# Expert loop: the transposes of x and of h put together, x evicted by two engines

## The diff under test

Layer 2 of tile t - 1 now runs right behind layer 1 of tile t, and the transposes of x follow it, right ahead of those of h. The transposed x lies in two PSUM banks; ScalarE evicts one half and VectorE the other. Layer 1 waits for weights first and for x last. VectorE evicts the transposed h ahead of scaling y. TensorE waits once for `early_y_saved`, since one of the banks was that of an early tile.

```diff
--- before.py
+++ after.py
@@ -1003,10 +1003,10 @@
 
     psum = ctx.enter_context(nc.psum_tensor("psum2", [P, 8, BANK], F32))
     rows_ps, rest_ps = psum[:, 0:2, :], psum[:, 2, :]
-    row_tails = [rest_ps[:, 0:TAIL], psum[:, 7, 0:TAIL]]
+    row_tails = [rest_ps[:, 0:TAIL], psum[:, 6, 0:TAIL]]
     small_ps, start_ps, tok_ps = rest_ps[:, TAIL:TAIL + 2], rest_ps[:, TAIL + 2:TAIL + 3], rest_ps[:, P:2 * P]
     head_ps, table_ps = psum[:, 0, :], psum[:, 1, :]
-    h_ps, hT_ps, xT_ps, y_ps = psum[:, 0:2, :], psum[:, 2:4, :], psum[:, 4, :], psum[:, 5, :]
+    h_ps, hT_ps, xT_ps, y_ps = psum[:, 0:2, :], psum[:, 2:4, :], [psum[:, 4, :], psum[:, 7, :]], psum[:, 5, :]
     early_h_ps = [psum[:, 3:5, :], psum[:, 5:7, :]]
     early_hT_ps = [psum[:, 3:5, :], psum[:, 5:7, :]]
     early_xT_ps, early_y_ps = [psum[:, 7, :], psum[:, 5, :]], [psum[:, 7, :], psum[:, 6, :]]
@@ -1022,7 +1022,7 @@
     w_loaded = [[sem(f"w_loaded{i}{n}") for n in ("even", "odd")] for i in range(WSLOTS)]
     w_ready, y_done = sem("w_ready"), sem("y_done")
     gathered, scattered = sem("gathered"), sem("scattered")
-    xT_full, xT_saved = sem("xT_full"), sem("xT_saved")
+    xT_full, xT_saved_a, xT_saved_b = sem("xT_full"), sem("xT_saved_a"), sem("xT_saved_b")
     h_full, h_saved_a, h_saved_b = sem("h_full"), sem("h_saved_a"), sem("h_saved_b")
     hT_full, hT_saved_a, hT_saved_b = sem("hT_full"), sem("hT_saved_a"), sem("hT_saved_b")
     y_saved = sem("y_saved")
@@ -1165,6 +1165,10 @@
             act.wait_ge(h_full, 2 * t + 1)
             nc.scalar.activation(h[:, 0:HALF], h_ps[:, 0, :], ACT.Relu).then_inc(h_saved_a, 1)
 
+        def save_x(t):
+            act.wait_ge(xT_full, t + 1)
+            nc.scalar.activation(xgT[:, 0:DC // 2, :].rearrange("p c d -> p (c d)"), xT_ps[0][:, 0:2 * P], ACT.Copy).then_inc(xT_saved_a, 1)
+
         def save_hT(t):
             act.wait_ge(hT_full, t + 1)
             nc.scalar.activation(hT[:, 0:4, :].rearrange("p c d -> p (c d)"), hT_ps[:, 0, :], ACT.Copy).then_inc(hT_saved_a, 1)
@@ -1184,10 +1188,16 @@
         act.wait_ge(plan_ready, 1)
         count = tile_count(act)
         copy_second1(0, first=True)
-        with act.Fori(0, SLOTS) as t:
+        save_x(0)
+        save_h(0)
+        copy_second1(1)
+        save_x(1)
+        save_hT(0)
+        with act.Fori(1, SLOTS) as t:
             with act.If(t < count):
                 save_h(t)
                 copy_second1(t + 1)
+                save_x(t + 1)
                 save_hT(t)
 
 
@@ -1277,13 +1287,14 @@
         def transpose_x(t):
             pe.wait_ge(gathered, 16 * (t + 1))
             for c in range(DC):
-                last = nc.tensor.transpose(xT_ps[:, c * P:(c + 1) * P], xg[:, c * P:(c + 1) * P], ident[:])
+                last = nc.tensor.transpose(xT_ps[c // 2][:, c % 2 * P:(c % 2 + 1) * P], xg[:, c * P:(c + 1) * P], ident[:])
             last.then_inc(xT_full, 1)
 
         def layer1(t, expert):
-            pe.wait_ge(xT_saved, t + 1)
             pe.wait_ge(w_ready, expert + 1)
             pe.wait_ge(second1_ready, t + 1)
+            pe.wait_ge(xT_saved_a, t + 1)
+            pe.wait_ge(xT_saved_b, t + 1)
             for half in range(2):
                 for c in range(DC):
                     at = c * FF + half * HALF
@@ -1341,6 +1352,7 @@
         pe.wait_ge(plan_ready, 1)
         count = tile_count(pe)
         now, _ = experts_of(0)
+        pe.wait_ge(early_y_saved, 1)
         transpose_x(0)
         early_layer2(1, 2, 4)
         layer1(0, now)
@@ -1351,8 +1363,8 @@
             with pe.If(t < count):
                 now, before = experts_of(t)
                 layer1(t, now)
+                layer2(t - 1, before)
                 transpose_x(t + 1)
-                layer2(t - 1, before)
                 transpose_h(t)
         _, before = experts_of(count)
         layer2(tile_count(pe, less=1), before)
@@ -1474,7 +1486,7 @@
 
         def save_x(t):
             dve.wait_ge(xT_full, t + 1)
-            nc.vector.tensor_copy(xgT[:].rearrange("p c d -> p (c d)"), xT_ps[:, :]).then_inc(xT_saved, 1)
+            nc.vector.tensor_copy(xgT[:, DC // 2:DC, :].rearrange("p c d -> p (c d)"), xT_ps[1][:, 0:2 * P]).then_inc(xT_saved_b, 1)
 
         def save_h(t):
             dve.wait_ge(h_full, 2 * t + 2)
@@ -1523,8 +1535,8 @@
             with dve.If(t < count):
                 save_h(t)
                 save_x(t + 1)
+                save_hT(t)
                 save_y(t - 1)
-                save_hT(t)
                 copy_second2(t)
         save_y(tile_count(dve, less=1))
 
```

## The program it belongs to

```python
q_pool = q.reshape(B, H, S // 2, 2, D).mean(axis=3)      # 4, 8, 576, 64
attn = softmax(scale * q_pool @ k.T)                     # 1152 keys
x = (attn @ v).transpose(0, 2, 1, 3).reshape(4, 576, 512)
for b in range(B):
    prev_e = -1
    for s in range(S):
        fresh_e = int(np.argmax(logits[b, s]))
        e = fresh_e if s == 0 or local_gate[b, s] < 0.5 else prev_e
        prev_e = e
        h = np.maximum(x[b, s] @ w1[e], 0.0)             # w1: 8, 512, 1024
        out[b, s] = p[e] * (h @ w2[e])                   # w2: 8, 1024, 512
```

## Baseline

| | |
|---|---|
| time, median of 3 | 881.99 us (877.86 to 883.65) |
| profiled execution, its time | 879.23 us |
| its span | 877.4 us |
| TensorE busy | 838.7 us (96%) |
| VectorE, ScalarE, GpSimd busy | 476.8, 398.0, 337.8 us |
| granted TensorE clock, mean | 0.982 |
| from 631.90 to 700.00 us: TensorE busy, granted clock | 68.10 us of 68.10, 1.00 |
| from one turn of the loop to the next (609.23 to 624.88 us) | 15.65 us |
| from one matmul pair to the next within a layer | 0.43 us |
| from the last pair of a layer to the first transpose | 0.53 us |
| VectorE, layer 2 weights copied for tile 0 (L1502) | 588.99 to 591.35 us |
| VectorE, y scaled (L1491), mean | 751 ns |

### Profiler output for the unedited kernel

One profiled execution on the slowest core, in us unless ns is written; L12 is line 12 of the kernel. 1 busy time (PEld: TensorE's weight loads), 2 busy tenths in 40 slices (PEclk: granted clock), 3 DMA queues, 4 the chain that ended last, 5 costly groups with the idle time before them and its releaser, 6 DMA issues. The chain is left out here.

```text
span 877.4 us, 14406 instructions
## 1 busy us (share of the span) xinstructions
PE 838.7 (96%) x5390; PEld 535.7 (61%) x5391; DVE 476.8 (54%) x668; ACT 398.0 (45%) x570; POOL 337.8 (38%) x327
## 2 busy tenths in 40 slices
PE   4899999999999999999999998898999999999995
PEld 4687887887878787778787764432333333333331
DVE  4577676675767759779776554522233242332422
ACT  1556565655655655555566551322322323223230
POOL 6663573375366347347338210011212222122211
PEclk7899999999999999999999999989999999999999
DMA  9623524434352385455751016737424376000100
GB/s 212 167 61 97 143 68 114 118 105 102 99 135 69 96 84 136 110 126 163 212 117 42 7 39 246 278 100 235 155 96 133 130 232 213 26 31 30 36 24 18
DMA packets 55368, 100.93 MB, mean 115 GB/s; under 512 B 28629, under 2 KB 28629, under 8 KB 55320
## 3 DMA queue, kind: packets, MB, share of 16 engines
q1 hardware_dynamic: 51752, 90.03, 38.1%
q0 software_dynamic: 3568, 10.23, 3.4%
HBM read 90.78 MB, written 9.99 MB: 115 GB/s over the span
## 5 line engine op out<-in xcount | busy, mean ns | idle before, releaser
L840 DVE TENSOR_REDUCE negmax<-psum 128x1 f32<-128x1152 f32 x144 | 195.3, 1357 | 104.9 <-PE psum L518 88.2
L658 ACT ACTIVATE probs<-psum,negmax 128x1152 f32<-128x1152 f32 x128 | 156.6, 1223 | 71.2 <-DVE negmax L840 67.1
L518 PE MATMUL psum<-kstack,qstack 128*128 128x384 f32 x768 | 170.7, 359 | 10.1 <-DVE kstack L407 6.4
L543 PE MATMUL psum<-ident,probs 128*128 128x128 f32 x1152 | 160.6, 275 | 5.9 <-ACT probs L658 2.8
L543 PEld LDWEIGHTS psum<-ident,probs 128*128 128x128 f32 x1152 | 133.5, 142 | 19.6 <-issue 6.3
L518 PEld LDWEIGHTS psum<-kstack,qstack 128*128 128x128 f32 x768 | 132.1, 194 | 17.0 <-ACT probs L658 10.4
L1309 PE MATMUL psum<-wbuf,shared 128*64 x288 | 130.5, 607 | 3.8 <-DVE second L1502 3.8
L1311 PE MATMUL psum<-second,shared 128*64 128x512 f32 x288 | 130.5, 607 | 0.0
L1290 PE MATMUL psum<-wbuf,xgT 128*64 x288 | 127.9, 597 | 0.3 <-issue 0.3
L653 ACT ACTIVATE pT<-psum 128x512 f32<-128x512 f32 x160 | 95.2, 595 | 72.5 <-PE psum L543 71.3
L1292 PE MATMUL psum<-second,xgT 128*64 128x512 f32 x288 | 127.9, 597 | 0.0
(11 more groups left out here) (238 smaller groups left out, 992.0 us busy)
## 6 DMA issues: line engine op xcount, KB each, us to landing
wbuf<-in_w SPq DMA_DIRECT2D x64, 512.0 KB, 4.8
qraw<-in_q_t SPq DMA_DIRECT2D x64, 288.0 KB, 5.1
kraw<-in_k_t SPq DMA_DIRECT2D x64, 288.0 KB, 6.5
vraw<-in_v_t SPq DMA_DIRECT2D x16, 576.0 KB
x_rows<-x_out SPq DMA_DIRECT2D x32, 128.0 KB
second<-in_w SPq DMA_DIRECT2D x8, 512.0 KB, 7.3
x_rows<-x_out SPq DMA_DIRECT2D x32, 16.0 KB
early_x<-x_rows,src_now POOLq DMA_INDIRECT x19, 3.5
```

The lines of the kernel that those rows point to most:

```text
L518: last = nc.tensor.matmul(dst[:, third, 0:THIRD], qstack[p % 2][:, part, tile_cols(side, i)], kstack[p % 2][:, side, third * THIRD:(third ...
L543: last = nc.tensor.transpose(dst[:, i * P:(i + 1) * P], probs[side][:, i, c * P:(c + 1) * P], ident[:])
L658: nc.scalar.activation(probs[side][:, i, :].rearrange("p (a b) -> p a b", a=3), slot(f, i)[:, :, 0:THIRD], ACT.Exp, bias=negmax[:, p % 2, ...
L840: nc.vector.tensor_reduce(negmax[:, p % 2, col:col + 1], slot(f, i)[:, :, 0:THIRD], AX.XY, ALU.max, negate=True).then_inc(max_ready, 1)
```

## Forecast, written ahead of the run

TensorE was taken to have no idle time in the expert loop, leaving starts, ends and switches. Minus 3.9, 1.7, 4.3 and 0.2, plus 0.7, made minus 9.4 us: 872.5 us expected, between 867 and 878.

## Timing with the edit

The kernel now needs 1.4% less time.

The changed kernel takes 868.3 us (median; 868.04 to 872.55), the kernel before 882.39 us (877.86 to 883.65) in the same comparison: a ratio of 0.986, with a 95% interval of 0.981 to 0.991. The range of 867 to 878 us held the time, and the time moved the way that was forecast.

A forecast was written before the change was run, and what follows sets the result against it.

The forecast's parts named there:

- The start: TensorE's wait for the gather of tile 2, covered by layer 2 of tile 0: minus 3.9 us, clock minus 1.7 us.
- The loop: One switch of two between layers and transposes left per tile: 0.15 to 0.30 us, estimate 0.25, 17 tiles, minus 4.3 us.
- Layer 1 does not wait for x: In the loop, the eviction of x in halves ends while h is transposed, so layer 1 need not wait for it.
- Ahead of the loop: Before the expert loop, the eviction of x in halves saves 0.2 us.
- The end: At the last layer 2, scaling y (0.75 us) stands between hT and VectorE's weight copy: plus 0.7 us.
- The rival: Layer 2 behind layer 1 finds hT or weights late: 0.6 us in 17 tiles, about 887 us; no separate chance given.

## Review

### Why the prediction was right, and which sizes in it were off

The prediction gave 872.5 us, in a range of 867 to 878, by five terms: 3.9 us for a wait at the start, 1.7 for the low clock behind it, 4.3 for the turns of the loop, 0.2 ahead of the loop, and 0.7 lost at the end. The kernel takes 868.3 us.

**Main cause.** Two things, both from the order of TensorE's work. Layer 2 of tile 0 covers the wait for the gather of tile 2: with that one turn put back in the old order a wait of 4.17 us and the low clock came back, the turn took 21.38 us instead of 15.35, and the kernel 874.2 us instead of 868.3. And a turn has one pair of switches between layer matmuls and transposes fewer: with the transposes of x moved inside layer 2, which adds a pair and changes no wait and no eviction, the turn went from 15.34 to 15.64 us and the kernel took 874.6 us. With all parts but the order it took 883.4 us against 882.0 before: nothing. But the second thing needs the other parts: with the order alone (875.3 us) the wait was gone and the turn stayed at 15.69 us.

**The start** was said to give 3.9 us of wait and 1.7 us of low clock, since the gather does not move. Right: the turn of tile 1 fell from 21.27 to 15.35 us, 5.92 us. Of these 0.30 are the turn's own, so 5.6 us are the wait and the clock. In the trace before, the four steps after the wait took 3.38 us, about 0.85 us each, the lower of the clock's two levels (1.2 GHz), against 0.43 us at 2.4 GHz; in the trace after that stretch runs at the upper level throughout. The Trainium skill, TensorE: Matmul & The Clock Gate, under "Loop structure matters more than you think", has TensorE go cold in a loop that waits for a DMA between matmuls; this trace agrees for the one such wait that it has, with 3.86 us of wait and four slow steps behind it.

**The loop** was said to give 0.15 us surely and 0.30 us at most per turn, estimate 0.25, so 4.3 us. The mechanism was right and the size low: the full 0.30 us came (15.65 to 15.34), 4.54 us in 15 turns by the trace. It came from other places than forecast, though. The 0.15 us called sure was a difference at the transposes of x, 0.59 us against 0.44. The 0.44 us was read at a place where TensorE came from matmuls in the form 128*128; behind a layer in the form 128*64 it is 0.49 us, so only 0.10 us went there. The rest is 0.10 us at the step out of layer 1, 0.05 us at the first pair behind the transposes of x, and 0.05 us at the transposes of h (1.02 us before, 0.97 after).

**Layer 1 does not wait for x**, the prediction said, since the eviction in halves ends while h is transposed. Right for the change as made: in the turn looked at x is out at 709.81 us and layer 1 starts at 710.16, 0.97 us behind the first transpose of h, no later than in the kernel before, where x had been out for long (1.02 us). But the prediction named only one of two conditions, and gave it no price. With the order alone the turn was 15.69 us: x left PSUM in one copy of 0.69 us, and layer 1 started 0.34 us late. With the new order of waits added it was 15.56 us; with the halves but the old waits 15.53 us; with both 15.34 us. A wait that had long been satisfied was not free where it stood behind the one that came last, 0.12 us in one pair of kernels, 0.19 us in the other; with the order alone, ScalarE's copy of the weights that one of them stands for had ended at 709.74 us, 4.3 us before x. The prediction left that part of the change out. By 17 turns, an estimate, the two partners together keep 0.35 x 17 = 6 us (5.5 us in the traces, from layer 1 of tile 0 to the last layer 2), as much as the switches give. The price stood in the trace before: ahead of the loop the transposes of x lie right before those of h, and there layer 1 of tile 1 began 1.32 us after the first transpose of h (586.64 to 587.96), with 0.29 us idle, in place of 1.02.

**Ahead of the loop** the same eviction in halves was said to save 0.2 us. It saved 0.36 us (from the transposes of x to layer 1 of tile 1, 1.76 us before and 1.40 after), but layer 1 of tile 0 had two steps at low clock instead of one, 0.33 us more, and the turn of tile 0 came out as before (12.73 and 12.71 us). That the clock rose later because of the change is not shown.

**The end** was said to cost 0.7 us, because VectorE scales y between its copy of hT and the weights' copy. Wrong in size: 0.2 us. The wait of the last layer 2 was 3.81 us before and 4.04 after; the five kernels with VectorE's new order all have 4.04 us, the three with the old one 3.81 to 3.86. From the start of hT's copy to that of the weights it was 1.06 us before (859.69 to 860.75) and 1.28 us after (848.37 to 849.65). Ahead of the weights' copy VectorE had stood 0.37 us without a releaser in the trace, and behind y that time no longer shows. The last layer 2 itself then took 0.33 us longer, at low clock (8.70 to 9.03 us up to the scaling of y), but over all the kernels that time went from 8.70 to 10.21 us whatever the order, so it is not put down to the change.

**The rival**, layer 2 late behind layer 1 by its three waits and address arithmetic, which would have made it about 887 us, did not occur: the step from the one to the other is 0.43 us, the bare pace.

**The sum.** The prediction's 9.4 us stand against 10.7 us between the two profiled spans: 0.8 us of the difference came from the turns (5.1 us instead of 4.3) and 0.5 us from the end (0.2 us lost instead of 0.7); what else differs cancels out (0.5 us gained up to layer 1 of tile 0 and 0.4 us lost in the last layer 2, neither shown to be the change's, and the 0.2 us ahead of the loop). The stretch between those two, which leaves both out, is 10.6 us shorter. The medians are 14.1 us apart, interval 8.2 to 16.4 us by the ratio. That the last 3.4 us belong to the change is not shown: before layer 1 of tile 0 begins the executions differ by up to 6 us among themselves, and the profiled execution of before was 3.2 us under its median. So of the 4.2 us by which the forecast was too high, 1.3 us are explained.

**Open.** What in a switch costs time. The layers use the array as 128x64, two products side by side; the transposes use it as 128x128. The Trainium skill, TensorEngine Tiling (Array Packing), under "Key Properties", says: "Changing tiling mode (not just tile) drains the TensorE". The trace agrees in sign: 0.53 us into the transposes where the pace is 0.43, and 0.59 us for four transposes with a layer behind them against 0.49 us with more transposes behind them. But no run changed the array's mode apart from the kind of work, so the drain is argued and not shown. Nor is it clear why a layer 1 with old waits starts 0.53 us after the halves of x are out, when behind the single copy it starts after 0.41 us; there three waits stand behind the first one for x instead of two. And no run changed VectorE's order of hT and y alone.

### What to carry to other kernels

Where TensorE is never idle, look for the time at the seams: put work of one kind together, so that the engine changes between kinds as rarely as dependences allow, and check that what the joined work must produce is evicted before the next consumer could start. Let the wait that ends last be the last in the list: here waits behind it were paid even though they were satisfied. And look for the one turn that differs: a single late gather, covered by moving 7 us of ready work ahead of it, was worth 5.6 us, the 17 shorter turns 5.1 us. Before a new order is priced, look in the old trace for a place where it already stands: here the start of tile 1 had it.

### What the runs showed of the hardware that was not expected

- Two satisfied semaphore waits placed behind the late one cost 0.12 us (15.69 against 15.56 us) and 0.19 us (15.53 against 15.34 us) of a turn. Three waits between layer 1 and layer 2 cost nothing: the step was 0.43 us, the pace within a layer. That TensorE had work queued while it passed them would explain it, and is not shown.
- Evicting half of x takes VectorE 0.42 us and ScalarE 0.38 us, against 0.69 us for the whole on VectorE: halving the columns does not halve the time.
- A small operation of VectorE was partly free: scaling y (0.74 us) ahead of a copy that had a gap of 0.37 us moved that copy by only 0.22 us.
